# First token group of a fused attention and expert kernel: eight block products per hidden block replaced by seven (Strassen's scheme)

**Profile.** One profiled execution on the slowest core, in us unless ns is written; L12 is line 12 of the kernel. 1 busy time (PEld: TensorE's weight loads), 2 busy tenths in 40 slices (PEclk: granted clock), 3 DMA queues, 4 the chain that ended last, 5 costly groups with the idle time before them and its releaser, 6 DMA issues.

```text
span 777.3 us, 14656 instructions
## 1 busy us (share of the span) xinstructions
PE 767.8 (99%) x4983; PEld 704.4 (91%) x4985; DVE 428.3 (55%) x925; ACT 224.8 (29%) x427; POOL 86.5 (11%) x122
## 2 busy tenths in 40 slices
PE   9999999999999999999999999999999999999996
PEld 6888999999999999999999999999989898998984
DVE  3566644233333488888467888886773532444221
ACT  2333323223233323322234223234102421422111
POOL 3553000000000000000002000000022122130211
PEclk9999999999999999999999999999999999999999
DMA  9998241221212121212453221231215332150000
GB/s 208 233 226 175 69 150 46 77 65 57 81 42 79 43 82 40 81 44 77 136 177 96 67 71 50 81 144 61 83 58 174 136 109 95 42 188 13 29 27 16
DMA packets 102094, 72.45 MB, mean 93 GB/s; under 512 B 46366, under 2 KB 87710, under 8 KB 101920
## 3 DMA queue, kind: packets, MB, share of 16 engines
q1 hardware_dynamic: 82928, 51.77, 24.8%
q0 software_dynamic: 4544, 16.33, 6.2%
q10 hardware_dynamic: 14576, 3.74, 2.8%
HBM read 63.14 MB, written 9.74 MB: 94 GB/s over the span
## 4 chain that ended last, share of the span: by engine, by line
PE 94%; SPq 3%; DMA 1%; issue 1%; DVE 0%; ACT 0%; POOL 0%; DVEq 0%; ACTq 0%; POOLq 0%
PE wide L1420 37%; PE bank L1439 19%; PE bank L2101 14%; PE bank L265 13%; PE bank L748 2%; PE wide L813 2%; SPq L510 1%; PE wide L780 1%; PE bank L803 1%; DMA v_nat<-in_v_dram 1%; PE wide L313 1%; PE bank L713 1%; PE wide L1451 1%; PE bank L718 1%; SPq L526 1%
## 5 line engine op out<-in xcount | busy, mean ns | idle before, releaser
L1420 PE MATMUL wide<-x,wh 128*128 128x384 f32 x1120 | 284.9, 335 | 0.2 <-DVE hid L1145 0.2
L1420 PEld LDWEIGHTS wide<-x,wh 128*128 128x128 f32 x1120 | 203.2, 188 | 3.7 <-DVE hid L1145 0.6
L1420 PE MATMUL wide<-x,wl 128*128 128x384 f32 x560 | 187.6, 335 | 0.0
L1420 PEld LDWEIGHTS wide<-x,wl 128*128 128x128 f32 x560 | 105.1, 188 | 0.0
L1020 ACT ACTIVATE hh<-hid 128x384 fp32r<-128x384 f32 x72 | 37.8, 526 | 189.5 <-DVE hid L1145 189.5
L1145 DVE TENSOR_TENSOR hid<-wide,a_sb 128x384 f32<-128x384 f32 x70 | 39.3, 561 | 96.8 <-PE wide L1420 82.3
L1439 PE MATMUL bank<-wh,hl 128*128 128x512 f32 x216 | 84.8, 393 | 0.0
L1439 PE MATMUL bank<-wl,hh 128*128 128x512 f32 x216 | 84.7, 392 | 0.0
L1439 PE MATMUL bank<-wh,hh 128*128 128x512 f32 x216 | 84.6, 391 | 0.0
L265 PE MATMUL bank<-xTh,expert_whl 128*128 128x384 f32 x320 | 82.1, 334 | 0.0
L2101 PE MATMUL bank<-expert_whl,hTh 128*128 128x512 f32 (+1 forms) x256 | 79.8, 392 | 0.0
(11 more groups left out here) (302 smaller groups left out, 946.2 us busy)
## 6 DMA issues: line engine op xcount, KB each, us to landing
expert_raw<-in_moe_w_dram SPq DMA_DIRECT2D x12, 1024.0 KB, 5.3
raw<-in_moe_w_a_dram SPq DMA_DIRECT2D x36, 256.0 KB, 3.3
raw<-in_moe_w_b_dram SPq DMA_DIRECT2D x36, 256.0 KB, 3.8
raw<-in_moe_w_out_dram SPq DMA_DIRECT2D x36, 256.0 KB, 2.7
q_nat<-in_q_dram SPq DMA_DIRECT2D x16, 256.0 KB, 6.0
k_nat<-in_k_dram SPq DMA_DIRECT2D x29, 128.0 KB, 5.5
x_rows<-x POOLq DMA_DIRECT2D x2, 1548.0 KB, 7.6
v_nat<-in_v_dram ACTq DMA_DIRECT2D x22, 128.0 KB, 5.4
```

The lines of the kernel that those rows point to most:

```text
L1420: last = pe.matmul(ps[:, 0:HALF], w[par][m][:, P * t:P * t + P], x[:, g, part, t, cols], start=(k0 == 0), stop=(k0 == 3 * KD - 1))
```

**Timings so far.**

- time, median of 3 runs: 778.68 us (778.3 to 780.35)
- span of the profiled execution: 777.3 us
- PE busy: 767.8 us (99%)
- DVE busy: 428.3 us (55%)
- ACT busy: 224.8 us (29%)
- POOL busy: 86.5 us (11%)
- PE share of the chain that ended last: 94%
- granted TensorE clock: full in all 40 slices

**Reference program.**

```python
# retention: q, k, v are (4, 8, 576, 64)
scores = scale * np.matmul(q, k.transpose(0, 1, 3, 2))
ret = scores * Dmat[None, :, :, :]          # Dmat: gamma_h ** (i - j) where i >= j, else 0
x = np.matmul(ret, v)                       # then transposed to (2304, 512)
...
# dense feed-forward: w_a, w_b (512, 1536), w_out (1536, 512)
a = x @ w_a
b = x @ w_b
x2 = a * b @ w_out
...
# routed experts: argmax gate over 8 experts, w1 (8, 512, 1024), w2 (8, 1024, 512)
h = np.maximum(x2[mask] @ w1[e], 0.0)
out[mask] = gate_w[mask, None] * (h @ w2[e])
```

**Patch.** It acts on the first group only. The columns of a and b together (256 for a block) and the 768 tokens are cut in two, and so is the depth of 512: the product of the 2 by 2 blocks is formed from seven block products of depth 256 (two chunks, three parts: six matmuls each), in place of eight.

- Sums of blocks of x (T1 to T4) and of weights (S1 to S3 and one more, for each hidden block) are formed by GpSimd.
- In the retention, the first two groups of x are now copied out as plain float32. For the first group ScalarE writes the high parts of seven blocks of 768 elements a partition, after steps 2, 4, 8, 9, 10 (two of them) and 11, and VectorE the low parts, after steps 3, 5, 9, 10, 11 (two) and 12. The second group is split later, in the first group's feed-forward. VectorE no longer writes low parts of x in the first eight steps.
- The seven products P1 to P7 of a block run one after the other over two banks. Copies and adds of ScalarE and VectorE between them (384 elements each) carry partial sums, and some products go on accumulating in a bank after such a copy.
- The weights to be split for a block grow from 1024 to 1792 elements a partition.
- After the seven products come all eighteen second products of the block before.
- Of block 0's products, P1 and P6 stand in retention step 14, P5 and P7 in step 15, P3, P4 and P2 after it.
- The buffers are laid out anew, and the broadcast load of the gate weights waits for the end of the first group.

```diff
+    def weight_sums(pool, F, par, landed):
+        pool.wait_ge(s_raw[par], landed)
+        A11, A12, A21, A22, S1, S2, S3 = (raw_up[par][:, 2 * P * i:2 * P * i + 2 * P] for i in range(PRODUCTS))
+        pool.tensor_tensor(S3, A11, A21, ALU.subtract).then_inc(s_sum, 1)
+        pool.tensor_tensor(S1, A21, A22, ALU.add).then_inc(s_sum, 1)
...
+    def product(pe, par, n, ps, start, stop):
+        s, last = WEIGHT_OF[n], None
+        for c in range(KD // 2):
+            at = slice(2 * P * s + P * c, 2 * P * s + P * c + P)
+            for w, part in ((wh_up, 0), (wh_up, 1), (wl_up, 0)):
+                last = pe.matmul(ps[:, 0:HALF], w[par][:, at], xs[:, X_OF[n], part, c, :],
+                                 start=(start and last is None), stop=(stop and c == 1 and w is wl_up),
+                                 skip_group_check=True)
+        last.then_inc(s_p, 1)
...
+    SPLIT_HIGH = {2: (X11,), 4: (X21,), 8: (X22,), 9: (T3,), 10: (T1, T2), 11: (T4,)}
+    SPLIT_LOW = {3: (X11,), 5: (X21,), 9: (X22,), 10: (T3,), 11: (T1, T2), 12: (T4,)}
...
+    def block_high(act, i):
+        if i in COPIED:
+            act.wait_ge(s_xh, COPIED[i])
+        else:
+            act.wait_ge(s_t, SUMMED[i])
+        act.activation(xs[:, i, 0, :, :], blocks[i] if i in blocks else x_sums[i][:, :, :], ACT.Copy).then_inc(s_xsh, 1)
...
             if n >= 0:
                 b, j = n // PAIRS, n % PAIRS
                 act.wait_ge(s_o, n + 1)
                 for g, rows, cols in pieces(b):
-                    last = act.activation(x[:, g, 0, j, rows], wide[:, cols], ACT.Copy)
+                    to = (x_first, x_second, x[2][0])[g]
+                    last = act.activation(to[:, j, rows], wide[:, cols], ACT.Copy)
                 last.then_inc(s_xh, 1)
+            for i in SPLIT_HIGH.get(n, ()):
+                block_high(act, i)
...
+            if n == ALL - 2:
+                pe.wait_ge(s_wl, 1)
+                pe.wait_ge(s_xsl, PRODUCTS)
+                strassen["product"](pe, 0, P1, bank[0], True, False)
+                strassen["product"](pe, 0, P6, bank[1], True, False)
...
+        def strassen_step(Fi, par, where):
...
+            pe.wait_ge(s_wh, Fi + 1)
+            pe.wait_ge(s_wl, Fi + 1)
...
+            product(pe, par, P1, A, True, False)
+            if not second:
+                pe.wait_ge(s_d, 4 * Fi)
+            product(pe, par, P6, B, True, False)
+            pe.wait_ge(s_c, 3 * Fi + 1)
+            product(pe, par, P5, A, False, False)
+            pe.wait_ge(s_c, 3 * Fi + 2)
+            product(pe, par, P7, B, False, False)
+            pe.wait_ge(s_c, 3 * Fi + 3)
+            product(pe, par, P3, A, False, True)
+            pe.wait_ge(s_d, 4 * Fi + 1)
+            product(pe, par, P4, B, False, True)
+            pe.wait_ge(s_d, 4 * Fi + 2)
+            product(pe, par, P2, A, True, True)
+            down_first(Fi - 1, 1 - par, 1, second)
+            down_first(Fi - 1, 1 - par, 0, second)
```

More of the change, by code:

```diff
@@ L55 @@
 FAR = 1 << 20
+PRODUCTS = 7
+X_SLOT = 4 * 2 * (KD // 2) * HALF
+X11, X21, X22, T1, T2, T3, T4 = range(PRODUCTS)
+P1, P6, P5, P7, P3, P4, P2 = range(PRODUCTS)
+WEIGHT_OF = (0, 5, 4, 6, 2, 3, 1)
+X_OF = (X11, T2, T1, T3, X22, T4, X21)
 C_ID, C_GQ, C_GK, C_GT, C_CAUSAL, C_CT, C_STRICT, C_IOTA, C_EM8, C_LT, C_T, C_PI, C_END = np.cumsum(
@@ L369, in attention_and_ffn @@
+    wl_out, wh_out = ([ex.at(f"w{part}_out{i}", [P, 512], ex.W + ex.W_SIZE * i + 2048 * n, F32R) for i in range(2)]
+                      for n, part in enumerate("lh"))
+    wl_up, wh_up = ([ex.at(f"w{part}_up{i}", [P, PRODUCTS * 2 * P], ex.W + ex.W_SIZE * i + 4096 + 7168 * n, F32R)
+                     for i in range(2)] for n, part in enumerate("lh"))
     s_wh = sem("s_wh")
     s_wl = sem("s_wl")
+    s_wh1 = sem("s_wh1")
+    s_sum = sem("s_sum")
     s_oh = sem("s_oh")
     s_ol = sem("s_ol")
-    s_a = sem("s_a")
@@ L374, in attention_and_ffn @@
-    s_b = sem("s_b")
+    s_p = sem("s_p")
+    s_c = sem("s_c")
+    s_d = sem("s_d")
     s_xl = sem("s_xl")
[L377 to L411, removed]
+    def weight_sums(pool, F, par, landed):
[3 more added lines that the diff above has]
+        pool.tensor_tensor(S1, A21, A22, ALU.add).then_inc(s_sum, 1)
+        pool.wait_ge(s_sum, 4 * F + 1)
+        pool.tensor_tensor(S2, A22, S3, ALU.subtract).then_inc(s_sum, 1)
+        pool.wait_ge(s_sum, 4 * F + 3)
+        pool.tensor_tensor(A21, A12, S2, ALU.subtract).then_inc(s_sum, 1)
@@ new lines, in attention_and_ffn, with keep_p1, keep_p6, keep_v @@
+    p1 = [ex.at(f"p1_{i}", [P, HALF], ex.SPARE + 1536 * i) for i in range(2)]
+    p6 = ex.at("p6", [P, HALF], ex.SPARE + 3072)
+    v_sum = ex.at("v_sum", [P, HALF], ex.SPARE + 4608)
+    def keep_p1(act, F, par, A):
+        act.wait_ge(s_p, PRODUCTS * F + 1)
+        act.activation(p1[par][:, :], A[:, 0:HALF], ACT.Copy).then_inc(s_c, 1)
+    def keep_p6(act, F, B):
+        act.wait_ge(s_p, PRODUCTS * F + 2)
+        act.activation(p6[:, :], B[:, 0:HALF], ACT.Copy).then_inc(s_c, 1)
+    def keep_v(act, F, A):
+        act.wait_ge(s_p, PRODUCTS * F + 3)
+        act.activation(v_sum[:, :], A[:, 0:HALF], ACT.Copy).then_inc(s_c, 1)
@@ new lines, in add_c22 @@
+    def add_c22(dve, F, B):
+        dve.wait_ge(s_p, PRODUCTS * F + 4)
+        dve.wait_ge(s_c, 3 * F + 3)
+        dve.tensor_tensor(v_sum[:, :], B[:, 0:HALF], v_sum[:, :], ALU.add).then_inc(s_d, 1)
+    strassen = dict(xs=xs, product=product, p1=p1, p6=p6, v_sum=v_sum, keep_p1=keep_p1, keep_p6=keep_p6, keep_v=keep_v,
+                    add_c22=add_c22, weight_sums=weight_sums, high_raw=high_raw, high_sums=high_sums, low_raw=low_raw,
+                    low_sums=low_sums, out_high=out_high, out_low=out_low, x_second=x_second)
@@ L429, in retention @@
+    qk_tail = [sb(f"qk_tail{i}", [P, H, D], F32, scope) for i in range(2)]
     q_nat = [sb(f"q_nat{i}", [P, 2, FULL, D], F32, scope) for i in range(PAIRS)]
@@ L592, in _ @@
                 decay_tail(pool, b).then_inc(s_td, 1)
+        for par in range(2):
+            strassen["weight_sums"](pool, par, par, 32)
     @block.scalar
@@ L678, in _ @@
                         dve.tensor_copy(new, add).then_inc(s_state, 1)
-            if n >= 0:
+            if n == ALL - 1:
+                strassen["add_c22"](dve, 0, bank[1])
+            if n >= LATE:
                 b, j = n // PAIRS, n % PAIRS
@@ L986, in _, with split_up @@
     def _(act):
-        def split_up(Fi, Fp, par, skip_use):
+        def split_up(Fi, Fp, par, after_first):
             act.wait_ge(s_raw[par], 32 * (Fp + 1))
[L990 to L997, removed]
+            if after_first:
+                act.wait_ge(s_p, PRODUCTS * (Fi - 1))
+            else:
+                act.wait_ge(s_b, 2 * (Fi - 1 - FB))
+            act.activation(wh_up[par][:, 0:1024], raw_up[par][:, 0:1024], ACT.Copy).then_inc(s_wh, 1)
@@ new lines, in high_first, with second_rows, strassen_step @@
+        def high_first(Fi, par):
+            act.wait_ge(s_hid, 2 * Fi + 2)
+            act.activation(hh_first[par][:, 0:HALF], c21[:, :], ACT.Copy).then_inc(s_hh, 1)
+        def second_rows(j):
+            act.activation(x[1][0][:, bass.ds(j, 1), :], x_second[:, bass.ds(j, 1), :], ACT.Copy).then_inc(s_x1h, 1)
+        def strassen_step(Fi, Fp, par, where, f):
+            if where == "first":
+                high_second(Fi, par)
+                high_first(Fi, par)
+                return
+            A, B = (ps_a, ps_b) if par == 0 else (ps_b, ps_a)
+            opening = where == "second"
+            if not opening:
+                act.wait_ge(s_hid, 2 * Fi - 2)
+            strassen["keep_p1"](act, Fi, par, A)
+            if where != "last":
+                strassen["high_raw"](act, Fi + 1, 1 - par, 32 * (Fp + par + 1))
+            act.wait_ge(s_hl, 2 * Fi - 1)
+            strassen["keep_p6"](act, Fi, B)
+            strassen["keep_v"](act, Fi, A)
+            if where == "last":
+                split_up(Fi + 1, Fp + par, 1 - par, True)
+            else:
+                strassen["high_sums"](act, Fi + 1, 1 - par)
+            split_down(Fi, Fp, par)
+            high_second(Fi, par)
+            high_first(Fi, par)
+            if where == "middle" and par == 0:
+                second_rows(f // 2 - 1)
@@ L1035, in step @@
             def step(Fi, Fp, par, where, f):
-                skip = first and where in ("first", "second")
-                opening = first and where == "first"
-                ending = where == "first" and not first
+                if first:
+                    strassen_step(Fi, Fp, par, where, f)
+                    return
+                ending = where == "first"
                 closing = g == GROUPS - 1 and where == "last"
@@ L1043, in step @@
                     after_rows(act, g - 1)
-                evacuate(Fi, par, 0, opening, skip)
-                high(Fi, par, 0, skip)
+                evacuate(Fi, par, 0)
+                high(Fi, par, 0)
                 if ending:
```

(138 more changed lines are left out.)

257 lines of the change are left out of this document (174 added, 83 removed).

**Effect.** The kernel now needs 2.9% more time.

The changed kernel takes 801.62 us (800.62 to 802.35), where the kernel before takes 779.39 us over the runs beside it: a ratio of 1.0288, with a 95% interval of 1.0273 to 1.0304. The forecast was 772.2 us.

What follows compares the result with a forecast made beforehand. The prediction took TensorE to bound the kernel: 12.5 us gained from dropped matmuls, less 5 us of retention delay and 1 us of waits, gives 6.5 us gained and 772.2 us, range 768 to 776.5 us.

Steps and rivals of the forecast that it cites:

- the first of the prediction: Retention and first group's blocks: TensorE is busy without a gap at full clock, so its queue sets the time.
- The gain of the seven products: First group's blocks: 6 of 48 matmuls dropped, 1.04 us a block, 12.5 us over twelve blocks.
- The delay in the retention: Retention: seven high parts behind ScalarE's copy of x each delay TensorE by some 0.7 us, 5 us in all.
- The waits in the run of seven: First group's seven products: chains of copies and adds fit with 0.1 to 0.3 us to spare; 1 us allowed, group meetings included.
- The forecast of 6.5 us: Whole kernel: net gain of 12.5 - 5 - 1 = 6.5 us.
- The side that was named as the strongest way to a loss: Run of seven: VectorE or ScalarE falls behind, every block waits 1.3 us, time near 781 us; slower given 0.07.

Runs made afterwards that it cites:

- the late high parts alone: Changed kernel with the 18 increments and ScalarE's seven high parts moved to just ahead of the next copy of x: 773.18 us, 0.9915 of the kernel before.

**Why the prediction was wrong.**

**The main cause.** The kernel became 22 us slower because VectorE's program got ten instructions shorter ahead of its loop over expert units, and the loop's code then lay so that each empty turn after the last product had to fetch code again. Three empty turns took 28.0 us in place of 3.5, all engines waited for VectorE at the end of the program (798.6 us, the others by 780 us), and instruction packets landed throughout. Nothing of the new scheme is needed for it. The changed kernel with 18 idle semaphore increments in VectorE's retention code took 778.05 us, 23.6 us less, and the kernel before with 90 of them took 804.15 us in place of 779.3, while 18 left it at 779.15. The trace shows the jumps and the packets, and the runs show that the place decides; how many blocks of code the loop touches was not seen directly.

The Trainium skill states a rule for this on its page "Runtime: NRT & Kernel Launch", section "Instruction fetch mechanics": the sequencer reads ahead only in sequence and holds two pages of code, and a taken branch whose target is in neither waits for a fetch. By that rule a loop that lies within two pages turns without fetches and one that reaches into a third does not. The trace agrees that the branches wait while packets land: 3.5 us without packets against 28.0 us with them. Where the pages begin no trace shows, and the expectation that was counted from the rule, that 90 increments would be harmless, came out wrong.

**The step that failed** is the first of the prediction: that TensorE bounds the kernel, "so the time moves by what its queue loses or gains". That held for the stretch that the change touches, and was carried to the whole program. TensorE's last product ended at 770.2 us before and at 771.4 us after, so up to there the profile shows 1.3 us lost and not 22. The other 20 us lay behind it, where TensorE has no work and VectorE's empty turns set the end. The waits at VectorE's branches also held back the low part of the last unit, for which TensorE waited 2.8 us; these are in the 1.3.

**The gain of the seven products** was right: 42 matmuls took 7.34 us and the eighteen second products 4.12, where 48 and 18 took 8.32 and 4.12, 1.0 us a block. TensorE's second group began at 231.54 us in place of 235.6, 4.1 us earlier, although the first product began 4.1 us later.

**The delay in the retention** was right in place and near in size. The forecast was 5 us, from the high parts that stood ahead of the copy of the transposed tails. TensorE waited 4.0 us for that copy, six times, and with the high parts moved to ScalarE's idle time the kernel took 773.18 us against 778.05, 4.9 us less.

**The waits in the run of seven** were put at 1 us in all and cost about 4.8, counted from 0.173 us a matmul. Block 1 lost 2.8 us (60 matmuls in 13.16 us, where 0.173 us each makes 10.4), most of it behind eight small setup operations of VectorE that stood ahead of the add for the fourth product; with them moved to the second group these matmuls took 11.15 us, 1.8 less than with the late high parts alone. The middle blocks lost 1.1 us more at their ends, because VectorE's subtract took 1.09 us beside one of GpSimd's sums and 0.55 alone; with the sums held back those late starts went. The forecast had taken VectorE's durations from rows as they stood and asked nothing of what would run beside them. About 0.9 us more was lost within the runs of seven.

**A term that was left out:** the second group's x lies in new buffers, and its 48 products take 8.48 us a block and not 8.35, 1.6 us over twelve blocks. With the third group's buffers read in their place the block took 8.35 us.

Taken together: 12.5 us gained, less 4.1, 4.8 and 1.6, leaves 2.0 us. The trace has 2.6: the matmuls that count tokens for the routing, at the end of the second group, start at 374.4 us against 377.0. Most of the rest is that the blocks of the kernel before ran at 8.35 us, a little over the 8.32 that were read from one of them. The forecast of 6.5 us would have been too high even without the fetches, and the kernel with the code moved back was only 1.2 us faster than the one before by its median (778.05 against 779.28). Its last product ended 2.1 us earlier (768.0 us against 770.2), but TensorE came to the final barrier only 0.9 us earlier (776.2 against 777.1): the longest of its own branches at the end took 2.17 us, where before it took 0.94. Whether that too is a matter of where the code lies was not tested.

The side that was named as the strongest way to a loss, VectorE or ScalarE falling behind in every block, did not come: the middle blocks were 0.6 to 1.0 us shorter than before. Its time of 781 us does not follow from its terms either: 1.3 us in each of twelve blocks is 15.6 us, and with the 12.5 gained and the 5 lost the sum is near 787.

**What to carry to other kernels.**

Where a program ends in loops with empty turns, look at which engine reaches the final barrier last and at the instruction queue in that stretch, before and after every change: an edit far ahead can move a loop's code and cost more than it saves, and a few idle instructions can move it back. Here 18 of them did, and 90 in the other kernel did the harm, so such a number has to be measured. Put extra work on an engine where it waits in its step and not behind the copy it has just finished, which is on the path of the next one. When GpSimd is given sums of SBUF data, read VectorE's durations beside them anew.

**What the runs showed of the hardware.**

- Where VectorE's loop fetched code in its empty turns, each of the three branches of a turn stood for 2.2 to 3.6 us: a turn took 28.0 / 3 = 9.3 us, and 3.5 / 3 = 1.2 us without fetches. The instruction packets are 8 KB each (58 packets, 0.48 MB).
- Code place alone moved the time of one and the same kernel by 25 us (779.15 us with 18 increments, 804.15 us with 90) and by 30 us (809.68 us with 180). In both slower ones TensorE's granted clock was 0.50 (1.2 GHz) for at least 2 and 4 us at or behind the end of its waits of 3.0 and 4.8 us, and that is part of the difference.
- A VectorE subtract of 384 float32 elements from two SBUF buffers took 552 ns alone and up to 1096 ns beside a GpSimd sum of 256 elements.
- Matmuls of 384 columns that read their moving operand from one pair of SBUF buffers followed each other at 8.48 / 48 = 0.177 us, and from another pair at 8.35 / 48 = 0.174 us, on an otherwise full queue. A shift of all buffers by 32 bytes changed neither.
